# Softmax probabilities as f16 halves, transposed by DMA, in a top-k attention with two feed-forward stages

## What was changed

The normalised probabilities are written as two f16 parts, high by ScalarE and low by GpSimd, scaled by 2^14, into rows padded to 640 keys. SyncE transposes both parts with one transposing DMA per tile (128 x 1280 f16), and one more of 32 x 1280 per head for the left-over queries. The TensorE transposes and ScalarE's copies of them go. The values are scaled and split into f16 parts per batch, on ScalarE and GpSimd; before, they stayed f32, and one pass over all values at the start gave their bound. The weighing runs once per pair of heads with 288 columns, three f16 products for each of five key blocks, at slots five or six after the pair's last tile. Keys are stored once (each half of the partitions holds its half of the keys) and not twice. The register loop is unrolled, the transpose's PSUM banks become a fourth feed-forward bank and a bank for spreading peaks.

```diff
-    kx = sb("keys", [P, 2, HG, S], FP32)
-    vn = sb("v_rows", [P, KB + 1, DM], FP32)
+    kx = sb("keys", [P, 2, HG, HALF], FP32)
...
+    vs = [sb(f"v_{part}", [P, NKB, DM], FP16) for part in ("high", "low")]
...
-    pt = sb("probs_T", [P, 2, PADDED], FP32)
+    rows = sb("prob_rows", [P, 3, 2, ROW], FP16)
+    pt = sb("probs_T", [P, HEAD_BUFFERS, 2 * NKB, CHUNK], FP16)
...
+            def send_probs(t):
+
+
+                if not t.exists() or t.left:
+                    return
+                dst = pt[:, t.head % HEAD_BUFFERS, :, :]
+                if t.j == 0:
+                    wait(sp, av_done, (t.head - HEAD_BUFFERS) // 2 + 1)
+                    part = slice(t.i * LEFT, (t.i + 1) * LEFT)
+                    sp.wait_ge(prob_low, t.n - t.r + 1)
+                    sp.dma_start_transpose(dst[:, :, FULL:CHUNK],
+                                           rows[part, 2, :, :].rearrange("p a k -> p (a k)")
+                                           ).then_inc(left_sent[t.pair() % 2], 16)
+                sp.wait_ge(prob_low, t.n + 1)
+                sp.dma_start_transpose(dst[:, :, t.j * P:(t.j + 1) * P],
+                                       rows[:, t.j, :, :].rearrange("p a k -> p (a k)")).then_inc(rows_sent[t.j], 16)
...
-                v_all = v_in.rearrange("(p a) n -> p (a n)", p=P)
-                sp.dma_start(v_first[:, :], v_all[:, 0:V_QUARTER]).then_inc(v_seen[0], 16)
...
-            def transpose_probs(t):
-                if not t.exists():
-                    return
-                pe.wait_ge(norm_done, t.count(1))
-
-                wait(pe, pt_copied, t.count())
-                row = sc[:, t.ring(RING), :]
-                for j in range(KB + 1):
-                    last = nc.tensor.transpose(ptp[:, j * P:(j + 1) * P], row[:, min(j * P, S - P):min((j + 1) * P, S)],
-                                               ident[:, :])
-                last.then_inc(transposed, 1)
-
             def weigh_values(t):
...
+                q = t.pair()
+                pe.wait_ge(v_low[t.g], t.batch + 1)
+
+                wait(pe, xt_low, q)
+                for sent in rows_sent:
+                    pe.wait_ge(sent, 16 * (t.head + 1))
+                pe.wait_ge(left_sent[q % 2], 32 * (q // 2 + 1))
+                for j in range(NKB):
+                    for n, (v_part, p_part) in enumerate(((0, 0), (0, 1), (1, 0))):
+                        for odd in range(2):
+                            head = t.head - 1 + odd
+                            first = head % H * D
+                            last = nc.tensor.matmul(xq[odd * D:(odd + 1) * D, 0:CHUNK],
+                                                    vs[v_part][:, j, first:first + D],
+                                                    pt[:, head % HEAD_BUFFERS, p_part * NKB + j, :],
+                                                    start=j == 0 and n == 0, stop=j == KB and n == 2)
+                last.then_inc(av_done, 1)
...
-                for pair in members:
-                    for j in range(KB + 1):
-                        for odd, (tile, head, queries, cols) in enumerate(pair):
-                            first = (t.g * HG + head) * D
-                            last = nc.tensor.matmul(
-                                xq[odd * D:(odd + 1) * D, cols], vn[:, j, first:first + D],
-                                pt[:, tile.ring(2), j * P + queries.start:j * P + queries.stop],
-                                start=j == 0, stop=j == KB)
-                last.then_inc(av_done, 1)
...
-                    transpose_probs(slot.next(-4))
...
-            def copy_probs(t):
+            def rows_free(t):
+
+                if t.left:
+                    for sent in left_sent:
+                        wait(act, sent, 32 * t.group)
+                else:
+                    wait(act, rows_sent[t.j], 16 * t.head)
+
+            def high_probs(t):
+
                 if not t.exists():
                     return
-                act.wait_ge(transposed, t.count(1))
-
-                wait(act, av_done, t.next(-2).group_count())
-                act.activation(pt[:, t.ring(2), :], ptp[:, 0:PADDED], ACT.Copy).then_inc(pt_copied, 1)
+                act.wait_ge(recip_done, t.n + 1)
+                rows_free(t)
+                r = t.ring(4)
+                act.activation(rows[:, rows_place(t), 0, 0:S], sc[:, t.ring(RING), :], ACT.Copy, scale=rinv[:, r:r + 1]
+                               ).then_inc(prob_high, 1)
...
+            def high_v(b, g):
+
+
+                act.wait_ge(v_scaled, b + 1)
+                wait(act, av_done, PAIRS * (2 * b - 1) + 2 * g + 2)
+                cols = slice(g * HG * D, (g + 1) * HG * D)
+                by = v_scale[:, b % 2:b % 2 + 1]
+                act.activation(vs[0][:, :, cols], vn[:, :, cols], ACT.Copy, scale=by).then_inc(v_high, 1)
+                act.activation(vn[:, :, cols], vn[:, :, cols], ACT.Copy, scale=by).then_inc(v_high, 1)
...
-                pool.tensor_scalar(total_e[:, r:r + 1], total[:, r:r + 1], 1e-9, None, ALU.add).then_inc(sum_done, 1)
-
-            def normalise(t):
+                pool.tensor_scalar(total_e[:, r:r + 1], total[:, r:r + 1], 1e-9, 1.0 / P_SCALE, ALU.add, ALU.mult
+                                   ).then_inc(sum_done, 1)
+
+            def low_probs(t):
+
+
                 if not t.exists():
                     return
-                wait_alone(pool, recip_done, t.count(1), passed_pool)
+                pool.wait_ge(prob_high, t.n + 1)
                 r = t.ring(4)
                 row = sc[:, t.ring(RING), :]
                 pool.tensor_scalar(row, row, rinv[:, r:r + 1], 1.0, ALU.mult, ALU.mult).then_inc(norm_done, 1)
+                pool.wait_ge(norm_done, t.n + 1)
+                pool.tensor_tensor(rows[:, rows_place(t), 1, 0:S], row, rows[:, rows_place(t), 0, 0:S], ALU.subtract
+                                   ).then_inc(prob_low, 1)
+
+            def low_v(b, g):
+
+                pool.wait_ge(v_high, 4 * b + 2 * g + 2)
+                cols = slice(g * HG * D, (g + 1) * HG * D)
+                pool.tensor_tensor(vs[1][:, :, cols], vn[:, :, cols], vs[0][:, :, cols], ALU.subtract
+                                   ).then_inc(v_low[g], 1)
```

More of the change, by code:

```diff
@@ L111, with v_slot @@
 AB_SCALE = 2.0 ** -45
[L112 to L138, removed]
+def v_slot(b, later, first):
+    return first if b == 0 else 2 * CT * b + later
@@ new lines @@
+V_LOADS = {v_slot(b, V_LOAD_SLOT, 0): b for b in range(1, B)}
+V_SUMS = {v_slot(b, V_SUM_SLOT, FIRST_V_SUM_SLOT) + (j // 2 if b == 0 else j): [] for b in range(B) for j in range(NKB)}
+for b in range(B):
+    for j in range(NKB):
+        V_SUMS[v_slot(b, V_SUM_SLOT, FIRST_V_SUM_SLOT) + (j // 2 if b == 0 else j)].append((b, j))
+V_BOUNDS = {v_slot(b, V_BOUND_SLOT, FIRST_V_BOUND_SLOT): b for b in range(B)}
+V_SCALES = {slot + 1: b for slot, b in V_BOUNDS.items()}
+V_SPLITS = {v_slot(b, V_SPLIT_SLOTS[g], FIRST_V_SPLIT_SLOTS[g]): (b, g) for b in range(B) for g in range(2)}
@@ L141, with __init__ @@
+SPREADS = sorted([(slot, "v", b) for slot, b in V_SCALES.items()]
+                 + [(W3O_SCALE_SLOT, "w3o", 0), (W_OUT_SCALE_SLOT, "w_out", 0)]
+                 + [(CT * (c + 1) + FIRST_UNIT_SLOT + X2_SPREAD, "x2", c) for c in range(NCHUNK)])
+SPREAD_NUMBER = {(kind, i): n for n, (slot, kind, i) in enumerate(SPREADS)}
 class Tile:
-    def __init__(self, chunk, s):
-        self.chunk, self.s = chunk.next(s // CT), s % CT
-        self.fixed = CT * self.chunk.off + self.s
+    def __init__(self, n):
+        self.n, self.chunk, self.s = n, n // CT, n % CT
@@ L147, in __init__ @@
         self.g, self.r = self.s // GT, self.s % GT
         self.left = self.r == 0
[L149 to L153, removed]
+        self.i, self.j = (self.r - 1) // 2, (self.r - 1) % 2
+        self.head = self.chunk * H + self.g * HG + self.i
+        self.group = self.chunk * 2 + self.g
+        self.batch = self.chunk // 2
     def exists(self):
-        return self.chunk.exists()
@@ L158, in at @@
[L158 to L163, removed]
-    def ring(self, n):
[L166 to L178, removed]
+        return 0 <= self.n < NT
@@ L181, with ends_pair, pair, weighed_in @@
+    def ring(self, n):
+        return self.n % n
+    def ends_pair(self):
+        return not self.left and self.i % 2 == 1 and self.j == 1
+    def pair(self):
+        return self.head // 2
+def weighed_in(slot):
+    for late in (5, 6):
+        t = Tile(slot - late)
+        if t.exists() and t.ends_pair() and late == (6 if t.pair() % PAIRS == 0 else 5):
+            return t
+    return None
 class Unit:
@@ L186, in __init__ @@
         self.second = self.kind in ("a", "b", "y")
-        self.c = period.next(-1) if self.second else period
+        self.c = period - 1 if self.second else period
         self.period = period
@@ L219, in previous_in_ring @@
             if item < 0:
-                period, item = period.next(-1), NU + WBLK - 1
```

(179 more changed lines are left out.)

688 lines of the change are left out of this document (261 added, 427 removed).

## What the kernel has to compute

```python
# q, k, v: 4 x 8 x 576 x 64, float32
scores = scale * np.matmul(q, k.transpose(0, 1, 3, 2))
kth = np.partition(scores, -32, axis=-1)[..., -32:-31]
mask = scores >= kth
scores = np.where(mask, scores, -1000000000.0)
scores = scores - np.max(scores, axis=-1, keepdims=True)
attn = np.exp(scores)
attn = attn / (np.sum(attn, axis=-1, keepdims=True) + 1e-09)
x = np.matmul(attn, v)            # then to (2304, 512)
h = x @ w_in                      # 512 -> 2048
x2 = (h * (1.0 / (1.0 + np.exp(-1.702 * h)))) @ w_out   # 2048 -> 512
y = (((x2 @ w1) * (x2 @ w2)) @ w3) @ w_out2             # 512 -> 1024 -> 1024 -> 512
```

## Baseline

| | us | share of the span |
|---|---|---|
| median of three runs | 1123.94 | |
| span of the profiled execution | 1122.7 | |
| TensorE matmul busy (PE) | 1055.9 | 94% |
| TensorE weight loads (PEld) | 765.4 | 68% |
| VectorE busy (DVE) | 857.9 | 76% |
| ScalarE busy (ACT) | 679.1 | 60% |
| GpSimd busy (POOL) | 568.3 | 51% |

### One profiled run, no edit

How to read it: one execution, slowest core, us unless ns; L and a number is a source line. 1 busy time by engine, 2 the same in 40 slices (tenths; PEclk the granted TensorE clock), 3 DMA queues, 4 the chain that set the end, 5 groups by cost and what they waited for, 6 DMA issues and landing times.

```text
span 1122.7 us, 27372 instructions
## 1 busy us (share of the span) xinstructions
PE 1055.9 (94%) x9350; PEld 765.4 (68%) x9350; DVE 857.9 (76%) x1955; ACT 679.1 (60%) x1358; POOL 568.3 (51%) x803
## 2 busy tenths in 40 slices
PE   2899997888899999999999989999999999999988
PEld 0445575655577777777777767777777777887766
DVE  5999987779898799878998789879987899332010
ACT  3787766768896477546764566557754676443112
POOL 1553377867886356544754365535653475313001
PEclk9999999898999999999999999999999999999989
DMA  9971177563273142604140324412230214034154
GB/s 311 326 263 52 38 252 214 172 176 97 75 224 103 48 114 61 177 11 131 29 124 23 98 68 115 122 50 92 68 106 20 79 30 123 1 97 114 39 146 141
DMA packets 64528, 127.15 MB, mean 113 GB/s; under 512 B 5760, under 2 KB 22656, under 8 KB 62592
## 3 DMA queue, kind: packets, MB, share of 16 engines
q1 hardware_dynamic: 64384, 125.33, 37.5%
HBM read 112.20 MB, written 13.11 MB: 112 GB/s over the span
## 4 chain that ended last, share of the span: by engine, by line
PE 63%; POOL 11%; DVE 9%; issue 8%; ACT 4%; DMA 4%; DVEq 0%; SPq 0%; POOLq 0%; ACTq 0%
PE ff_ps L780 44%; PE x_T_ps L730 6%; PE scores_ps L685 5%; PE probs_T_ps L699 5%; PE ff_ps L772 3%; POOL scores L1340 3%; DVE top L1119 1%; DVE search L1122 1%; ACT penalty L908 1%; DMA piece<-w 1%; POOL g_low L1379 1%; POOL scores L1365 1%; DVE search L1128 1%; POOL w_out_low L1390 1%; POOL w_in_low L1390 1%
## 5 line engine op out<-in xcount | busy, mean ns | idle before, releaser
L1340 POOL TENSOR_TENSOR scores<-scores,penalty 128x576 f32<-128x576 f32 x144 | 203.2, 1411 | 148.8 <-ACT penalty L908 144.2
L780 PE MATMUL ff_ps<-x_high,w_ring 128*128 128x288 f16 x1024 | 197.0, 289 | 3.8 <-DVE x_low L1272 3.8
L897 ACT ACTIVATE scores<-scores_ps 128x576 f32<-128x576 f32 x144 | 93.3, 648 | 100.6 <-PE scores_ps L685 100.1
L908 ACT ACTIVATE penalty<-scores,edges 128x576 f32<-128x576 f32 x144 | 111.0, 771 | 66.2 <-POOL edges L1348 64.2
L780 PE MATMUL ff_ps<-x_low,w_ring 128*128 128x288 f16 x512 | 147.5, 288 | 0.0
L780 PE MATMUL ff_ps<-x_T_high,w_in_high 128*128 128x288 f16 x448 | 129.6, 289 | 7.1 <-DVE gate L1152 6.5
L699 PE MATMUL probs_T_ps<-identity,scores 128*128 128x128 f32 x720 | 106.9, 280 | 25.8 <-POOL scores L1365 23.0
L685 PE MATMUL scores_ps<-keys,queries 64*64 64x288 f32 (+1 forms) x1280 | 109.2, 449 | 21.4 <-DMA keys<-k_T 11.6
L780 PE MATMUL ff_ps<-x_T_high,w_in_low 128*128 128x288 f16 x448 | 129.1, 288 | 0.0
L780 PE MATMUL ff_ps<-x_T_low,w_in_high 128*128 128x288 f16 x448 | 129.1, 288 | 0.0
L780 PE MATMUL ff_ps<-g_high,w_out_high 128*128 128x288 f16 x448 | 128.4, 287 | 0.0
(11 more groups left out here) (107 smaller groups left out, 2272.8 us busy)
## 6 DMA issues: line engine op xcount, KB each, us to landing
w_ring<-second_weights SPq DMA_DIRECT2D x192, 256.0 KB, 2.7
queries<-q_T SPq DMA_DIRECT2D x32, 288.0 KB, 4.4
keys<-k_T SPq DMA_DIRECT2D x16, 576.0 KB, 8.3
out<-y_out SPq DMA_DIRECT2D x32, 144.0 KB, 2.8
v_rows<-v_rows_in SPq DMA_DIRECT2D x8, 512.0 KB, 4.4
w_T<-w_T_in SPq DMA_DIRECT2D x2, 2048.0 KB, 25.2
second_weight<-w SPq DMA_DIRECT2D x2, 2048.0 KB, 11.7
w_in_whole<-w_in SPq DMA_DIRECT2D x1, 4096.0 KB, 12.5
```

The source lines that it names most:

```text
L780: last = nc.tensor.matmul(out, stationary[i], moving[j], start=first and n == 0, stop=last_one and n == 2)
L897: act.activation(sc[:, t.ring(RING), :].rearrange("p (a b) -> p a b", a=2), ps[:, :, 0:HALF], ACT.Copy).then_inc(s_copied, 1)
L908: act.activation(pen[:, :], sc[:, t.ring(RING), :], ACT.Relu, bias=thr[:, r:r + 1], scale=-PENALTY).then_inc(pen_done, 1)
L1340: pool.tensor_tensor(row, row, pen[:, :], ALU.subtract).then_inc(masked_done, 1)
```

## Expected

TensorE, full in the steady stretch, was taken as the bound until it meets VectorE. From 1124 us, minus 40 (steady stretch), minus 15 (start), plus 12 (GpSimd's pass during weight splitting) gave 1081; predicted 1080 us, range 1025 to 1180.

## Timing with the edit

Change in run time: +2.4%.

The changed kernel takes 1150.86 us, the median of four runs (1148.69 to 1152.51), against 1123.43 us (1120.04 to 1125.16, four runs): a ratio of 1.0241, 95% interval 1.022 to 1.0263. It is slower by 27 us. The experiments were timed in two later rounds, in which the kernel before took 1126.08 and 1125.08 us; the ratios given with them are to these, and totals of different rounds agree to some 3 us.

A forecast was written before the change was run, and what follows sets the result against it.

The forecast's parts named there:

- its extra pass costs about 12 us there: Around 140 to 300 us, where GpSimd splits weights, its second pass over each row was to add about 12 us.
- The start loads less and gives perhaps 15 us: At the start of the kernel, smaller loads were to save perhaps 15 us.
- the remaining terms of the sum: Steady stretch: 5 to 7 us gained a chunk, over seven chunks some 40 us.
- TensorE's relief: Steady stretch: transposes gone and weighing cheaper, so TensorE gives up 7 to 15 us of some 118 us a chunk.
- The new pace of the steady stretch: Steady stretch: 111 to 113 us a chunk expected with in-order queues on four nearly full engines, 5 to 7 us gained.
- seven chunks: Steady stretch: the gain of 5 to 7 us a chunk was counted over seven chunks, some 40 us.
- the circle through GpSimd that was forecast: GpSimd's work in one slot, penalty through new subtraction, low parts and small steps: 5.9 us, plus hand-overs.
- The way to the other side that was named: Transposing DMAs at half a plain copy's rate or less hold TensorE and weight loads: 7.5 us a slot, about 1220 us.

## Review

### Why the prediction was wrong

**The main cause.** The change moves work from TensorE to GpSimd. In the first 51 of the 144 tiles TensorE waits (it is busy for some 69% of that time, and was for 85% before), so that taking work from it gives little there, and what lengthens the circle of waits through GpSimd counts: these tiles lost 62.4 us, and the rest of the kernel gained 35.9. The largest single cost is the added GpSimd pass that makes the low part of the probabilities. With it cut to 16 of 576 columns the changed kernel takes 1091.05 us and not 1150.86, 60 us less and 3% under the kernel before; 30 of these 60 us lie in the first 51 tiles and 30 in the steady stretch. The same kind of pass put into the kernel before, with nothing else changed, took it from 1125.08 to 1148.81 us. Next come the values: with those of the second to fourth batch loaded, summed and split for 16 columns only, the changed kernel takes 1124.03 us, 27 us less. Third is the order: GpSimd's new queue has the added pass, and a wait for ScalarE's high part, ahead of splitting a piece of the weights; with the piece first again the changed kernel takes 1130.89 us, 20 us less. Fourth, with a tenth of the bytes in the transposing DMAs it takes 1133.46 us, 17 us less. With the short pass and the old order together it takes 1076.38 us.

**The step that failed: "its extra pass costs about 12 us there"**, the term for the stretch in which GpSimd splits the weights. Between the 25th and the 52nd tile the kernel went from 198.3 to 243.0 us, +44.7. The forecast counted one pass at less than its own time (27 passes of 1.28 us are 35 us) and nothing else. Each measured by the run that takes it out, the stretch has 16.9 us for the pass (near the term), 19.4 us for the order, which the whole edit shows (the excerpt above does not) and the sum had no term for, 12.0 us for loading, scaling and splitting the values of the second batch, also without a term, and 6.0 us for the bytes of the transposing DMAs. Taken singly these come to 54.3 us, more than 44.7, so they overlap a little.

**The second step that failed, by as much: "The start loads less and gives perhaps 15 us".** The first 24 tiles took 17.7 us more (159.1 to 176.8), 32.7 us off the forecast, just as 44.7 is off 12; the remaining terms of the sum are off by 4. The first penalty subtraction comes 2.2 us sooner (22.2 to 20.0 us), and that is all that shows of the smaller loads. With the pass for the low part cut short, 12.9 of the 17.7 us are gone. The same kind of pass in the kernel before costs 3.8 us there, no more than two traces can differ, so in the changed kernel it meets something more, and what that is stays open.

**TensorE's relief: right. The new pace of the steady stretch: right in size, in part by luck.** The relief was put at 7 to 15 us a chunk; TensorE's busy time in the steady stretch fell by 65.1 us in 5.1 chunks, 12.7 a chunk. The new weighing was forecast at 1.9 us a pair with the two heads side by side, and takes 1.96 us for 30 matmuls; the step per chunk was forecast at 111 to 113 us with a gain of 5 to 7. Between the 52nd and the last tile, 92 tiles or 5.1 chunks, the time fell from 612.0 to 580.3 us: 113.5 us a chunk, a gain of 6.2. The forecast had no term for the values, which cost 14.9 us of this stretch (565.4 us with nearly all of their work gone after the first batch, 110.6 a chunk, a gain of 9.1); the guess of 111 to 113 happens to lie between the paces with and without them, and the kernel before took 119.7 a chunk where the forecast had 118, so that the gain fits better than its working. The count failed too: seven chunks were taken, with the steady stretch from about 300 us on, but the splitting lasts to 357 us and 5.1 chunks run at this pace, so 31.7 us and not 40 came back, with 4.2 more in the end. What limits the stretch is in part the circle through GpSimd that was forecast: with the pass for the low part cut to 16 columns the stretch takes 550.3 us, with TensorE busy for 97% of it and not 93%. The chain of the changed kernel, first with TensorE full and then on that circle:

```profile
654.06 1.96 PE x_T_ps L669 x30
656.02 5.99 PE ff_ps L715 x48
...
691.13 0.78 ACT prob_rows L860
691.92 0.09 issue
692.01 0.76 POOL scores L1326
692.76 0.07 issue
692.84 1.29 POOL prob_rows L1328
```

**The way to the other side that was named, transposing DMAs at half the rate of a plain copy, did not come in the steady stretch, and in the splitting stretch only as a side cost.** They were put at 3.4 us from issue to landing, and a full tile of 128 x 1280 lands in 3.5 us in the steady stretch (median; 3.4 with the smaller ones of the left-over queries). In the splitting stretch the median of a full tile is 5.0 us and the longest 9.9, and TensorE waits for them four times, 20.4 us in all; but with a tenth of their bytes that stretch takes 237.0 us and not 243.0. The kernel got slower mainly for another reason than the one named. The Trainium skill (Advanced Engine Details and Errata, X-Bar Transpose) says that transposing DMAs on TRN2 are as fast as regular ones. For the time to landing the trace agrees roughly: 3.5 us for 320 KB, and 3.0 for the plain 256 KB. For the DMA engines' time it does not: with a tenth of the transposed bytes the steady stretch moved 83 GB/s at a DMA share of 0.29, and the rest of the transposed bytes took another 46 GB/s and 0.28, some 1.7 times as much engine time per byte.

### What to carry to other kernels

Price work that moves to another engine separately in each stage, by which engine's queue closes the circle there; a gain in the steady stretch is multiplied only by the tiles that run at that pace. In an in-order queue, the place of a new operation, and whom it waits for, can cost as much as the operation (19.4 us against 16.9 between the 25th and the 52nd tile): compare the order of the queues in the diff, and keep what frees a load buffer ahead of what waits for another engine. Work that returns only now and then, as the splitting of the values with each batch, needs a term of its own (27 us here). Before an operand is split into two parts to save matmuls, ask in every stage whether the engine that makes the low part has room: here TensorE gave up 85 us of busy time and the kernel still became 27 us slower.

### What the runs showed of the hardware

- A transposing DMA holds SyncE's queue longer than a plain one: its issue takes 1.35 us, against 0.33 for a load of the weight ring (medians of the steady stretch). With a tenth of the bytes the issue still takes 1.10 us, and the DMA lands after 2.3 us.

```profile
672.36 0.33 SPq L549 DMA_DIRECT2D w_ring<-second_weights  x1
672.73 1.35 SPq L492 DMA_TRANSPOSE probs_T<-prob_rows  x1
```

- GpSimd's time for rows of one size, 128 x 576, depends on the operands: 0.75 us with one row as input, 1.15 us with the same row twice, 1.28 us with an f32 and an f16 row (and an f16 result), 1.41 us with two f32 rows. The Trainium skill (GPSIMD Engine Reference, Elementwise, side-by-side cycle accounting) has the two inputs of such an operation take turns at one read port. The trace agrees in that two f32 rows took 1.41 us and one took 0.75; the shorter times with one row twice or with an f16 row show that the price also depends on which rows are read and written.
- Waiting TensorE also became slower: between the 25th and the 52nd tile the granted clock fell from a mean of 0.96 (kernel before) to 0.82 of 2.4 GHz, the lower level being 1.2, and rose again to 0.88 with the weight piece put back ahead of the added pass. From 260.0 to 266.3 us it was 1.00, with TensorE busy for 3.29 of the 6.3 us. From 266.3 to 274.6 TensorE did next to nothing (0.01 us) while it waited for a transposing DMA, and the mean was 0.51; the weighing of 30 matmuls behind that wait ran at 0.50 and took 3.81 us, where it takes 1.96 us in the steady stretch. So here the lower clock followed idle time and lengthened what came after it; how much of the 44.7 us that these tiles lost is due to it was not separated. The lines are from the chain:

```profile
266.29 8.05 DMA probs_T<-prob_rows
274.34 0.25 issue
274.59 3.81 PE x_T_ps L669 x30
```
